# Turned tokens moved by 16 SBUF-to-SBUF transfers per block, in place of four stores to DRAM and two loads

## The diff under test

The DRAM tensor `turned_dram` and its semaphore go. Each of the 16 new transfers takes one group of 32 partitions of `turned`, for one feature position (3 pieces, 128 columns), to 32 partitions of `x_raw`: 96 runs of 512 bytes. Before, a store had 192 runs of 512 bytes and a load 192 of 2048 bytes. The wait for the former block's low halves moves ahead of all transfers; the turn waits for the former block's arrival in `x_raw`.

```diff
-        turned_dram = nc.dram_tensor("turned_dram", [2, d_model, N], F32, kind="Internal").ap()
...
-        s_gone = sem("s_gone")
...
                     sp.wait_ge(s_turned, b.count(1))
+                    ge(sp, s_xtlo, b.count(PIECES, -PIECES))
+                    by_piece = turned.rearrange("p (k r) n -> p r k n", k=PIECES)
                     for a in range(QUADS):
-                        sp.dma_start(turned_dram[q, :, a * P:(a + 1) * P].rearrange("(c i) n -> i c n", i=Q),
-                                     turned[a * Q:(a + 1) * Q, :, :]).then_inc(s_gone, 16)
-                    sp.wait_ge(s_gone, b.count(16 * QUADS))
-
-                    ge(sp, s_xtlo, b.count(PIECES, -PIECES))
-                    for at in (0, REST):
-                        sp.dma_start(x_raw[at:at + REST, :, :],
-                                     turned_dram[q].rearrange("(k i) n -> i k n", i=REST)).then_inc(s_back, 16)
+                        for at in range(0, P, Q):
+                            sp.dma_start(x_raw[at:at + Q, :, a * P:(a + 1) * P],
+                                         by_piece[a * Q:(a + 1) * Q, at // Q % (REST // Q), :, :]).then_inc(s_back, 16)
...
-                act.wait_ge(s_back, b.count(32, 32))
+                act.wait_ge(s_back, b.count(16 * QUADS * QUADS, 16 * QUADS * QUADS))
...
-                ge(dve, s_gone, b.count(16 * QUADS))
+                ge(dve, s_back, b.count(16 * QUADS * QUADS))
```

## The program it belongs to

```python
# x: (4, 4096, 192), weight_gen: (4, 4096, 8, 7), w_in: (192, 2048), w_out: (2048, 192), all float32
w = np.exp(weight_gen - weight_gen.max(-1, keepdims=True))
w = w / (w.sum(-1, keepdims=True) + 1e-9)            # softmax over 7 taps
x_pad = zeros(6 tokens) ++ x                         # per batch, along the sequence
mixed = einsum('bshk,bskhg->bshg', w, windows_of_7(x_pad))   # 8 heads of 24 features
h = mixed.reshape(16384, 192) @ w_in
g = np.where(h > 0, h, np.exp(np.minimum(h, 0)) - 1)  # ELU
out = g @ w_out
```

## Baseline

| | before |
|---|---|
| device time, median of 3 | 1155.86 us (1155.42 to 1157.0) |
| profiled execution, its own time / span | 1157.96 us / 1156.2 us |
| PE busy | 1129.3 us (98%) |
| DVE busy | 919.6 us (80%) |
| ACT busy | 881.1 us (76%) |
| POOL busy | 807.3 us (70%) |
| granted TensorE clock, mean | 0.996 |
| DMA queue q1 | 58720 packets, 87.42 MB, 26.7% of 16 engines' span |
| HBM read / written | 62.63 MB / 24.77 MB |

### One profiled run, no edit

The page is one execution under the profiler, slowest core; times in us unless marked ns, Lnnn a source line. Parts: engine busy times, 40 slices in busy tenths (PEclk is TensorE's granted clock), DMA queues, the critical chain, the costliest instruction groups (busy, mean ns, idle before and its releaser), DMA issues.

```text
span 1156.2 us, 31986 instructions
## 1 busy us (share of the span) xinstructions
PE 1129.3 (98%) x12848; PEld 1023.0 (88%) x12848; DVE 919.6 (80%) x1463; ACT 881.1 (76%) x1517; POOL 807.3 (70%) x368
## 2 busy tenths in 40 slices
PE   4999999999999999999999999999999999999998
PEld 3778999999998899999999999999999999999997
DVE  7867877888777878777878778888778787787776
ACT  5677777777777777787777777777777777777775
POOL 7979666787666787666786666886666886767410
PEclk9999999999999999999999999999999999999999
DMA  7222133322133321233321233321333221332200
GB/s 226 75 73 79 40 94 93 92 77 56 53 93 93 92 66 49 71 92 93 92 65 40 81 92 93 90 66 29 93 93 92 86 62 37 92 93 54 56 15 15
DMA packets 58774, 88.02 MB, mean 76 GB/s; under 512 B 5224, under 2 KB 38500, under 8 KB 58720
## 3 DMA queue, kind: packets, MB, share of 16 engines
q1 hardware_dynamic: 58720, 87.42, 26.7%
HBM read 62.63 MB, written 24.77 MB: 76 GB/s over the span
## 4 chain that ended last, share of the span: by engine, by line
PE 86%; DVE 6%; DMA 3%; ACT 2%; POOL 2%; issue 1%; SPq 1%; DVEq 0%
PE acc L928 44%; PE slot L913 41%; DVE g_lo L841 2%; DMA x_raw<-turned_dram 1%; DVE slot L835 1%; DMA turned_dram<-turned 1%; DVE slot L829 1%; ACT em L677 1%; POOL xt_lo L508 1%; DVE em L824 1%; DVE outs L817 1%; POOL prod L479 0%; ACT em L672 0%; DMA xwin<-in_x_dram 0%; SPq L402 0%
## 5 line engine op out<-in xcount | busy, mean ns | idle before, releaser
L928 PE MATMUL acc<-wout,g_hi 64*128 64x384 f32 x4096 | 542.2, 343 | 6.1 <-ACT g_hi L689 5.6
L928 PEld LDWEIGHTS acc<-wout,g_lo 64*128 64x128 f32 x4096 | 368.9, 184 | 5.3 <-DVE g_lo L841 4.3
L928 PE MATMUL acc<-wout,g_lo 64*128 64x192 f32 x4096 | 372.7, 260 | 1.0 <-DVE g_lo L841 0.4
L928 PEld LDWEIGHTS acc<-wout,g_hi 64*128 64x128 f32 x4096 | 328.8, 187 | 27.6 <-ACT g_hi L689 3.8
L841 DVE TENSOR_TENSOR g_lo<-slot,g_hi 128x512 fp32r<-128x512 f32 x512 | 343.5, 688 | 4.7
L689 ACT ACTIVATE g_hi<-slot 128x512 fp32r<-128x512 f32 x512 | 304.8, 595 | 54.3 <-DVE slot L835 27.5
L835 DVE SCALAR_TENSOR_TENSOR slot<-em,slot 128x512 f32<-128x512 f32 x352 | 244.7, 696 | 88.5 <-ACT em L682 88.4
L508 POOL TENSOR_TENSOR xt_lo<-x_raw,xt 128x512 fp32r<-128x512 f32 x93 | 118.7, 1291 | 281.1 <-ACT xt L665 281.1
L672 ACT ACTIVATE em<-slot 128x512 f32<-128x512 f32 x352 | 208.4, 592 | 133.8 <-PE slot L913 133.5
L469 POOL TENSOR_TENSOR prod<-xwin,probs 128x5376 f32<-128x5376 f32 (+2 forms) x34 | 297.5, 8752 | 6.2 <-POOL probs L464 5.0
L682 ACT ACTIVATE em<-em 128x512 f32<-128x512 f32 x352 | 222.6, 632 | 11.2
(11 more groups left out here) (56 smaller groups left out, 418.9 us busy)
## 6 DMA issues: line engine op xcount, KB each, us to landing
xwin<-in_x_dram SPq DMA_DIRECT2D x29, 960.0 KB, 5.7
x_raw<-turned_dram SPq DMA_DIRECT2D x62, 384.0 KB, 4.9
out_dram<-outs SPq DMA_DIRECT2D x32, 384.0 KB, 2.6
turned_dram<-turned SPq DMA_DIRECT2D x124, 96.0 KB, 4.2
wg<-in_weight_gen_dram SPq DMA_DIRECT2D x32, 112.0 KB, 2.6
xwin<-in_x_dram SPq DMA_DIRECT2D x2, 768.0 KB, 4.3
win_raw<-in_moe_w_in_dram SPq DMA_DIRECT2D x24, 64.0 KB, 3.2
wout_raw<-in_moe_w_out_dram SPq DMA_DIRECT2D x4, 384.0 KB, 4.2
```

Of the source, the lines that this page charges most:

```text
L928: last = pe.matmul(acc[t][:, cols], g[rows, f % GBUFS, chunk(t)], wout[rows, f, 0:cols.stop - cols.start], start=(f == 0 and g is g_hi and ...
```

## Expected

TensorE was taken to set the time, busy for 98% of the span. Saving 0 to 1 us once in the first turn, plus a few tenths of later waits, gave about 0.7 us less: 1155.2 us, range 1152 to 1163.

## Timing with the edit

Change in run time: +0.56%.

The changed kernel takes 1163.96 us (median of 5, 1161.04 to 1164.13) where the kernel before took 1155.86 us (median of 5, 1155.42 to 1157.91). The ratio is 1.0056, with a 95% interval of 1.0043 to 1.0069: slower by about half a per cent. The profiled execution's span is 1162.1 us against 1156.2 us, 5.9 us more, at the same mean granted clock (0.996).

The account below looks back on a forecast made before the run.

Parts of the forecast that it names:

- That steady blocks would not pay: Steady blocks: TensorE sets the time, so pieces arriving some 2 us sooner gain almost nothing in each block.
- The price of an issue: SyncE's queue after each turn: 16 transfers at about 0.48 us each add 7.7 us of issue time.
- The sum: From turn to pieces: 7.7 us of issues, 2.1 us of landing and a few tenths, about 10 us.
- the slower case: All blocks: 0.62 us per issue and landing 4.9 us behind the last, about 1186 us; slower had chance 0.28.
- the first turn's forecast saving: First turn, on the path: about 10 us in place of 10.3, so 0 to 1 us saved, once.
- The landing: End of each row of transfers: data lands about 2 us behind the last one, as a store meeting an idle queue.
- Only the first turn on the path: Start of the run: the first turn is on the path; later waits were to give only a few tenths.
- The forecast's own 10 us: First turn, from its end to the pieces' arrival: the new way takes about 10 us.
- The rival named for a slower kernel: Pieces 2.9 us later, 1 us of it reaching TensorE in 30 blocks, about 1186 us; slower had chance 0.28.

## Afterwards

### Why the prediction was wrong

**Main cause.** SyncE issues the 16 transfers one behind the other at 0.64 us each, 10.2 us, and in the first two turns that queue of issues lies on the path. From the turn to ScalarE's use the first turn went from 10.3 to 12.6 us and the second from 10.0 to 12.4 us; 4.4 of the 5.9 us by which the profiled span grew were there by the second block. About 0.8 us of each is a single issue that took 1.44 us in place of 0.60; in later blocks without such an issue the use came 11.6 us after the turn. With 8 of the 16 transfers left out the kernel took 1154.04 us, below the kernel before (ratio 0.9967), while with all 16 at half their bytes it stayed at 1163.83 us (ratio 1.0048). With the 16 transfers in the first two turns alone it was as slow as the whole change (ratio 1.0051). In that kernel and in the one with half the bytes a part of the loss is TensorE's granted clock, which was at its lower level for 6.8 us behind the first late arrival; how large a part was not tried.

**That steady blocks would not pay: right.** The forecast said that TensorE sets the time there and that ScalarE's wait for the pieces costs nothing while it is short. (The 5.6 us that it read as TensorE's waits for high halves are waits for `g_hi`, the ELU's result; for the pieces `xt` of ScalarE's `high_parts` it waited 1.1 us, once.) The pieces came 0.4 us sooner after the turn in the block at 600 us, not 2 us, and it didn't matter. The waits grew from 25.1 to 34.0 us over the span, and yet both kernels ran at 34.88 us per block from the 11th to the 27th; with the way through DRAM back in four turns out of 31 the ratio was 0.999 (0.9981 to 1.0).

**The price of an issue: wrong, the step that failed first.** The sum took 0.48 us from the stores to DRAM, whose four issues took 1.89 us in a block. A transfer of the new form took 0.60 us with 0.04 us to the next, so 16 took 10.2 and not 7.7 us. The right price stood nearby, on two loads into the same tile (1.24 us for two in the first turn), and was put into the slower case only. The term is multiplied by 16, so its 0.16 us became 2.5 us. With the slow issue, 0.8 us more, the first turn's forecast saving of 0 to 1 us turned into a loss of 2.3.

**The landing: right in size, counted twice in part.** Forecast as about 2 us behind the last issue, measured as 2.0 (median of 496), and 1.9 with half the bytes. But both this 2.0 and the store's 2.05 that it was taken from run from the start of an issue, so behind the end of the last one it is 1.4 us. The sum counted one issue of about 0.5 us too many, which hid a part of the price that was too low.

**Only the first turn on the path: wrong.** The second turn was left out of the sum, because the kernel before shows no DMA in its chain there. Its pieces had landed 8.9 us after the turn and lay ready for 1.1 us until ScalarE took them at 10.0. The forecast's own 10 us would have fitted; the 12.4 us that the row of issues took did not, and the second block added 2.3 us.

**Left out altogether: what SyncE issues after the transfers, and slow issues.** In the third and the fourth turn, with one or two issues of 1.0 to 1.9 us each, the pieces came 0.8 us later than before, and 1.1 us were added by the fifth store; that the slow issues make it was not tried. In two late blocks the input loads are issued behind the turned tokens. The load of `wg` went out 10.75 us later than before in absolute time, of which 4.6 us were the lag already there; VectorE waited for it, and about 1.2 us came in around these blocks. With the way through DRAM back in these two turns and the first two, the three blocks took 104.64 us against 105.98 with the 16 transfers and 104.76 before, so the 1.2 us does come from those turns. That it comes through the wait for `wg` is read from the chain, and was not tried by itself.

**The rival named for a slower kernel: right in the issue price, wrong in the rest.** It had 0.62 us per issue, but a landing of 4.9 us (measured 2.0) and a loss of 1 us in each of 30 blocks, for 1186 us. The loss came in a few blocks and was 8.1 us by the medians.

**Merging small transfers.** For one transfer the issue takes 0.60 us of the 2.0 us from its start to the landing; for 16 in a row it is 10.2 us, and the last one lands 1.4 us behind them. The Trainium skill, "DMA: Bandwidth & Descriptors", section "Issuing engines are not separate DMA queues", says that the sequencer's time to start a DMA "is usually small relative to the DMA itself". For the row of 16 this trace goes against it. The section "Rules for kernel authors" of the same page advises to merge small transfers, since below 64 KB one pays mostly overhead. The trace agrees: transfers of 48 KB and of 24 KB took the same time to issue (10.23 and 10.21 us for 16) and nearly the same to land.

### What to carry to other kernels

Count the transfers that one queue must issue between the event and its use, and price them by the nearest row of the same destination and shape: a path with fewer bytes and one hop less can be longer when it has more issues. Look for the blocks where the transfer is on the path, the first ones above all, since a tuned steady state may hide the change entirely; for a transfer that isn't in the chain, read how long its data lay ready before the use; in the second turn here that was 1.1 us, and the lateness beyond it counted in full. And look at what stands behind the new issues in the same queue.

### What the runs showed of the hardware

The time of an issue does not follow the bytes or the number of runs: 96 runs of 512 bytes from SBUF to SBUF took 0.60 us, 96 of 256 bytes the same, and a store of 192 runs of 512 bytes to DRAM 0.45 us. What of the form sets it was not tried. Single issues took much longer without a change of form (1.44 us in each of the first two turns, up to 1.87 us in the span); they stood in the first four turns and the last, and none from the fifth to the 30th took 0.9 us. One such issue falls straight onto the path in each of the first two turns; the cause is open.

TensorE's granted clock was at its lower level for 3.4 us in the changed kernel behind a wait of 3.4 us for the first pieces, and for 6.8 us with the 16 transfers in the first two turns alone, behind a wait of 3.1 us. In the kernel before it stayed at the upper level behind a wait of 1.1 us in the same place.
